# Five of the six sums of a causal mix made by adding DMAs from GpSimd's queue

## What was changed

For blocks 1 to 15, VectorE makes the seven products in five lots, which stand after the numerators of steps 1 to 5: products 0 and 1, then 2, 3, 4, and in the fifth lot 5 and 6. Sums 1 to 5 are DMAs from GpSimd's queue, each of one product tile (128 partitions x 768 float32, 384 KB) that is added into the running sum. A sum waits for its product and for the sum before it. A product from the third on writes into one of two tiles, and waits until the sum that read that tile has landed. The last sum, which also lays the heads out for the transposes, stays on VectorE, in step 6, and waits for sum 5. Block 0's mix is as before. The core of the diff (new semaphores are left out, and the old lots of the mix, which block 0 keeps in the same order):

```diff
+            def sums(b):
+                for k in range(1, K - 1):
+                    n = (b - 1) * SUMS + k - 1
+                    pool.wait_ge(s_prod, (b - 1) * K + k + 1)
+                    when(pool, s_summed, 16 * n)
+                    pool.dma_start(late_mixed, late_prod[k % 2], accum_op=ALU.add).then_inc(s_summed, 16)
+
+            late_mixed = late_g[:, edge[2]:edge[3]]
+            late_prod = [late_g[:, edge[4] + n * J * D:edge[4] + (n + 1) * J * D] for n in range(2)]
+            for b in range(1, NB):
+                sums(b)
+
 
...
+            def product(b, k, dst, done):
                 rows = xc[:, :].rearrange("p (r d) -> p r d", d=D)
-                lo, hi = MIX_LOTS[lot:lot + 2]
-                if lo == 0:
+                w = taps[:, bass.ds(b * J, J), :, k:k + 1].rearrange("p t h k -> p (t h) k")\
+                    .to_broadcast([P, J * H, G])
+                nc.vector.tensor_tensor(
+                    dst.rearrange("p j (h g) -> p j h g", g=G),
+                    rows[:, k:k + J, :].rearrange("p j (h g) -> p j h g", g=G),
+                    w.rearrange("p (t h) g -> p t h g", t=J), ALU.mult).then_inc(done, 1)
+
...
+            PRODUCTS = [[0, 1], [2], [3], [4], [5, 6]]
+
+            def products(b, lot):
+                if lot == 0:
                     dve.wait_ge(s_x, x_loaded(b))
...
+                for k in PRODUCTS[lot]:
+                    if k > 2:
+                        dve.wait_ge(s_summed, 16 * ((b - 1) * SUMS + k - 2))
+                    product(b, k, mixed[:, :, :] if k == 0 else prod[:, k % 2, :, :], s_prod)
+
+            def finish_mix(b):
+                dve.wait_ge(s_prod, b * K)
+                dve.wait_ge(s_summed, 16 * b * SUMS)
+                dve.wait_ge(s_t1, b)
+                last_sum(K - 1)
 
...
-                    if 0 < i < len(MIX_LOTS) and have(b + 1):
-                        mix(b + 1, i - 1)
+                    if 0 < i <= len(PRODUCTS) and have(b + 1):
+                        products(b + 1, i - 1)
+                    if i == STEPS - 2 and have(b + 1):
+                        finish_mix(b + 1)
```

More of the change, by code:

```diff
@@ L121, in causal_mix_then_two_ffn_kernel @@
         s_mix = sem("s_mix")
+        s_prod = sem("s_prod")
+        s_summed = sem("s_summed")
         s_attn = sem("s_attn")
@@ L234, in result @@
             return y2, y2s[:, :, :].rearrange("p j d -> p (j d)")
+        XLOADS = 1 + BATCH
+        SUMS = K - 2
         TAP_LOTS = [(0, J), (J, 2 * J), (2 * J, TPP)]
@@ L302, in _ @@
                                base=0, pattern=[[-1, P]], channel_multiplier=1).then_inc(s_ident, 1)
-        XLOADS = 1 + BATCH
+            def sums(b):
[8 more added lines that the diff above has]
+                sums(b)
         def x_loaded(b):
@@ L682, in _ @@
                     MIX.append(("mult", k + 2))
-            MIX_LOTS = [0, 3, 5, 7, 9, 11, len(MIX)]
-            def mix(b, lot):
+            def product(b, k, dst, done):
                 rows = xc[:, :].rearrange("p (r d) -> p r d", d=D)
-                lo, hi = MIX_LOTS[lot:lot + 2]
-                if lo == 0:
-                    dve.wait_ge(s_x, x_loaded(b))
[L690 to L716, removed]
@@ new lines, in product, with last_sum @@
+                w = taps[:, bass.ds(b * J, J), :, k:k + 1].rearrange("p t h k -> p (t h) k")\
[4 more added lines that the diff above has]
+                    w.rearrange("p (t h) g -> p t h g", t=J), ALU.mult).then_inc(done, 1)
+            def last_sum(k):
+                m = mixed[:, :, :].rearrange("p (c q) d -> p c q d", q=2)
+                v = prod[:, k % 2, :, :].rearrange("p (c q) d -> p c q d", q=2)
+                nc.vector.tensor_tensor(heads(attn), m[:, :, :, 0:P], v[:, :, :, 0:P], ALU.add).then_inc(s_attn, 1)
+                nc.vector.tensor_tensor(tails(attn), m[:, :, :, P:D], v[:, :, :, P:D], ALU.add).then_inc(s_attn, 1)
@@ new lines, in first_mix @@
+            def first_mix():
+                dve.wait_ge(s_x, x_loaded(0))
+                for op, k in MIX:
+                    if op == "mult":
+                        if k > 2:
+                            dve.wait_ge(s_mix, MIX.index(("add", k - 2)) + 1)
+                        product(0, k, mixed[:, :, :] if k == 0 else prod[:, k % 2, :, :], s_mix)
+                        continue
+                    need = max(MIX.index(("mult", k)), MIX.index(("mult", 0)), MIX.index(("add", k - 1)) if k > 1 else 0)
+                    dve.wait_ge(s_mix, need + 1)
+                    if k < K - 1:
+                        nc.vector.tensor_tensor(mixed[:, :, :], mixed[:, :, :], prod[:, k % 2, :, :], ALU.add)\
+                            .then_inc(s_mix, 1)
+                    else:
+                        last_sum(k)
@@ new lines, in _ @@
+            PRODUCTS = [[0, 1], [2], [3], [4], [5, 6]]
+            def products(b, lot):
+                if lot == 0:
+                    dve.wait_ge(s_x, x_loaded(b))
+                for k in PRODUCTS[lot]:
+                    if k > 2:
+                        dve.wait_ge(s_summed, 16 * ((b - 1) * SUMS + k - 2))
[5 more added lines that the diff above has]
+                last_sum(K - 1)
@@ L833, in _ @@
             taps_dve(0, True)
-            for lot in range(len(MIX_LOTS) - 1):
-                mix(0, lot)
+            first_mix()
             split_win_lo(0, 0)
```

## The computation

```python
w = softmax(weight_gen, axis=-1)                       # (2, 4096, 8 heads, 7 taps)
mix = np.einsum('bshk,bskhg->bshg', w, x_unf)          # x_unf: each token with the 6 before it
h = x @ w_in;  x = (h * (1.0 / (1.0 + np.exp(-h)))) @ w_out
h = x @ w_in2
P = a[0] + a[1] * h + a[2] * h**2 + a[3] * h**3
Q = 1.0 + abs(b[0]) * abs(h) + abs(b[1]) * h**2
out = (P / (Q + 1e-06)) @ w_out2
```

## Where the time went without the edit

| | |
|---|---|
| median of 3 runs | 1325.18 us (1325.07 to 1326.81) |
| span of the profiled execution | 1327.3 us |
| TensorE matmul busy | 1284.5 us, 97% |
| VectorE busy | 1193.9 us, 90% |
| ScalarE busy | 1009.5 us, 76% |
| GpSimd busy | 1.7 us |
| DMA, all queues | 31.46 MB, mean 24 GB/s |
| chain that ended last | PE 92%, ACT 3%, DVE 2%, issue 1%, DMA 1% |

### Its profile

The page is one execution under the profiler, slowest core; times in us unless marked ns, Lnnn a source line. Parts: engine busy times, 40 slices in busy tenths (PEclk is TensorE's granted clock), DMA queues, the critical chain, the costliest instruction groups (busy, mean ns, idle before and its releaser), DMA issues.

```text
span 1327.3 us, 18041 instructions
## 1 busy us (share of the span) xinstructions
PE 1284.5 (97%) x6848; PEld 1170.4 (88%) x6848; DVE 1193.9 (90%) x1149; ACT 1009.5 (76%) x1012; POOL 1.7 (0%) x8
## 2 busy tenths in 40 slices
PE   2999999999999999999999999999999999999888
PEld 2888999999999999999999999999999999999777
DVE  6979898989989899898999989899898999987997
ACT  3467877877877877877877877877877877878975
POOL 0000000000000000000000000000000000000000
PEclk9999999999999999999999999999999999999989
DMA  9400000000000000000000000000000000000000
GB/s 255 106 6 4 28 12 30 12 30 0 12 30 12 30 0 12 30 12 30 12 30 0 12 30 12 30 0 13 28 12 30 12 30 0 12 0 13 1 0 24
DMA packets 10373, 31.46 MB, mean 24 GB/s; under 512 B 1013, under 2 KB 5491, under 8 KB 9713
## 3 DMA queue, kind: packets, MB, share of 16 engines
q1 hardware_dynamic: 10352, 31.19, 7.6%
HBM read 24.89 MB, written 6.29 MB: 23 GB/s over the span
## 4 chain that ended last, share of the span: by engine, by line
PE 92%; ACT 3%; DVE 2%; issue 1%; DMA 1%; SPq 0%; DVEq 0%; ACTq 0%
PE y L350 48%; PE h L339 42%; DMA num<-in_moe_w_in_dram 1%; DVE den L654 1%; PE y L317 1%; PE h L317 0%; ACT inv L515 0%; ACT L482 0%; DVE num L637 0%; ACT num L500 0%; PE y L339 0%; ACT g L482 0%; DVE den L661 0%; DVE num L645 0%; PE y L319 0%
## 5 line engine op out<-in xcount | busy, mean ns | idle before, releaser
L350 PE MATMUL y<-wout,g 128*128 128x192 f32 x2048 | 353.6, 326 | 1.5 <-ACT g L482 1.5
L350 PEld LDWEIGHTS y<-wout,g 128*128 128x128 f32 x2048 | 338.0, 190 | 10.7 <-ACT g L482 1.9
L350 PE MATMUL y<-wout,num 128*128 128x192 f32 x1920 | 331.7, 326 | 1.7 <-DVE num L673 1.5
L350 PEld LDWEIGHTS y<-wout,num 128*128 128x128 f32 x1920 | 315.2, 190 | 2.4 <-DVE num L673 1.8
L482 ACT ACTIVATE g<-h 128x1024 f32<-128x1024 f32 x128 | 131.4, 1027 | 168.1 <-PE h L339 161.7
L637 DVE TENSOR_TENSOR num<-num,sq 128x1024 f32<-128x1024 f32 x128 | 156.4, 1222 | 68.2 <-ACT num L500 68.2
L339 PE MATMUL h<-x_a_hi,win_a_hi 128*128 128x512 f32 x504 | 176.8, 432 | 11.1 <-DVE num L645 6.0
L490 ACT ACTIVATE sq<-h 128x1024 f32<-128x1024 f32 x124 | 126.7, 1022 | 66.5 <-PE h L339 66.0
L661 DVE SCALAR_TENSOR_TENSOR den<-den,inv 128x1024 f32<-128x1024 f32 x127 | 150.0, 1218 | 27.7 <-ACT inv L520 27.7
L654 DVE SCALAR_TENSOR_TENSOR den<-sq,babs,den 128x1024 f32<-128x1024 f32 x128 | 163.6, 1278 | 1.7 <-ACT den L507 1.2
L645 DVE SCALAR_TENSOR_TENSOR num<-h,aneg,num 128x1024 f32<-128x1024 f32 x124 | 158.9, 1282 | 3.0
(11 more groups left out here) (82 smaller groups left out, 1043.3 us busy)
## 6 DMA issues: line engine op xcount, KB each, us to landing
late_g<-in_x_dram SPq DMA_DIRECT2D x14, 960.0 KB
out_dram<-y2s SPq DMA_DIRECT2D x15, 384.0 KB, 2.3
wout<-in_moe_w_out_dram SPq DMA_DIRECT2D x2, 1536.0 KB, 22.7
late_g<-in_weight_gen_dram SPq DMA_DIRECT2D x1, 1568.0 KB, 23.5
num<-in_moe_w_in_dram SPq DMA_DIRECT2D x1, 1024.0 KB, 10.6
num<-in_moe_w_in_dram SPq DMA_DIRECT2D x2, 512.0 KB, 14.7
den<-in_moe_w_in_dram SPq DMA_DIRECT2D x1, 1024.0 KB, 11.9
den<-in_moe_w_in_dram SPq DMA_DIRECT2D x2, 512.0 KB, 17.4
```

The costliest lines, as they stand in the source:

```text
L350: last = nc.tensor.matmul(y[:, j // 2, (j % 2) * D:(j % 2 + 1) * D], g[:, q * NT + j * P:q * NT + (j + 1) * P], wout[n][:, f, :], start=(f ...
```

## On the chip

The kernel needs nearly the same time, 0.46% more.

| | before | after |
|---|---|---|
| median of 9 runs | 1326.38 us (1325.0 to 1334.15) | 1333.27 us (1332.31 to 1337.34) |
| ratio | | 1.0046, 95% interval 1.0029 to 1.0064 |
| span of the profiled execution | 1327.3 us | 1335.3 us |

By the ratio the change makes the kernel slower by 0.46%; the two medians lie 6.9 us apart. The profiled execution after is the longest of its nine (the others span 1330.3 to 1332.6 us), so the two traces lie further apart than the medians, 8 us.

What follows compares the result with a forecast made beforehand. TensorE was taken to bound the kernel: 71 us taken from VectorE become idle time, and adding DMAs of 5 to 7 us fit under 8.8 us, adding no waits. Forecast 1325.5 us, 8 in 10 between 1322 and 1338.

Steps and rivals of the forecast that it cites:

- the direction: Whole kernel: faster by over 0.2% had chance 0.07, within 0.2% 0.62, slower by over 0.2% 0.31.
- TensorE sets the time in mid-kernel: Stretch of 80 us in mid-kernel: TensorE busy all 80.00 us, VectorE 73.14 us, so 71 us freed bring no gain.
- an adding DMA fits between two steps: Products 6 and last sum: an adding DMA, estimated at 5 to 7 us, stays under about 8.8 us, causing no new waits.
- a step is 9.75 us: Step length in the blocks where the change acts, from 19.49 us between the sums of two steps.
- The other side: Before product 6 and last sum, 15 blocks: adding DMAs of some 12 us, kernel near 1370 us; slower by over 0.2%: 0.31.
- 3 us a block: With adding DMAs of some 12 us, the next numerator and TensorE come late by some 3 us in each of 15 blocks.
- the steady part: Mid-kernel stretches and steps of 9.75 us, from which no new waits were expected; within 0.2% had chance 0.62.

## Afterwards

### Why the range held and the direction did not

**The main cause.** The kernel became 0.46% slower by the ratio (the medians are 1333.27 and 1326.38 us) because of 5 of the 75 adding DMAs, those of block 1. With block 1's sums put back on VectorE and the other 70 DMAs kept, the kernel took 1324.77 us, a ratio of 0.9985 (0.9968 to 1.0003) to the kernel before; with block 1's five DMAs alone it took 1335.0 us, a ratio of 1.0066 (1.0045 to 1.0087). So the five cost some 8.5 us. Block 1 is mixed in the first pass of the loop, in which TensorE has only the first layer to work on. There VectorE made products 4 and 5 back to back and then stood still for 3.40 and 3.56 us, while sums 4 and 5 went one after the other through DMAs of 3.9 us each. TensorE reached the transposes of block 1 and idled 4.86 us. With those two sums on VectorE the idle time was 0.65 us and the kernel took 1328.03 us, a ratio of 1.0014 (0.9998 to 1.003), so sums 4 and 5 account for 5.2 of the 8.5 us. The other 3.3 us are left to sums 1 to 3. The DMA of sum 1 took 11.05 us beside the weight loads, and VectorE stood still for 3.73 us; by which way this reaches TensorE stays open, since in the one trace with these three alone as DMAs of block 1 TensorE idled only those 0.65 us ahead of the transposes.

**What held: TensorE sets the time in mid-kernel, so VectorE's freed time buys nothing there.** The prediction said that 71 us taken from VectorE would become idle time. VectorE's busy time fell by 66 us (0.88 us a sum, where the prediction took 0.95), and TensorE was busy for 80.00 of 80 us in the middle stretches before and after.

**What held: an adding DMA fits between two steps.** The prediction allowed 8.8 us from a product to the landing of its sum and estimated 5 to 7 us. From issue to landing it took 3.9 us, and after the first pass VectorE never waited for one. The Trainium skill, in "DMA: Bandwidth & Descriptors", section "Anatomy of one DMA — SWDGE (gpsimd) path", gives a DMA of GpSimd's queue a fixed 2.0 us and its bytes at 436 GB/s; for 384 KB that would be an estimate of 2.9 us. The trace has 3.9 us for the adding form, and the measurement decides.

**What failed: "a step is 9.75 us", taken from mid-kernel and used for all 15 blocks.** In the first pass a step of TensorE takes 4.88 us, and VectorE, which makes up the taps of the later blocks there, is behind TensorE: it put no time at all between products 4 and 5. So the distance in which a DMA was to hide, 8.8 us, was not there for one block of fifteen. The rows that would have told it were in the trace of before: in the first pass the sums of block 1 stand back to back from 57.00 to 62.75 us, and TensorE's transposes of that block start at 63.08 us. So any delay of VectorE beyond 63.08 - 62.75 = 0.33 us had to reach TensorE there. Two sums of 0.95 us that become two DMAs of 3.9 us, with the gaps up to their issue, lengthen that piece from 5.8 to 10.8 us.

**The other side was named with the right mechanism and the wrong place.** The forecast's way to a slower kernel was that VectorE stands before product 6 and before the last sum, and TensorE comes late. That is what happened, but not since a DMA takes 12 us in each of 15 blocks, at a cost of some 45 us in all: at 3.9 us it happened in one block, and the kernel lost 7 us. (The prediction's 3 us a block do not follow from its own numbers: 60 us less the 49 us there, less 4.75 us of freed time, would be some 6 us.) A chance of 0.62 for no difference over 0.2% rested on the steady part alone. That 1333.27 us lies between 1322 and 1338 us is therefore in part luck: the slower side of the range was argued with slow DMAs in every block, and the loss came from a block that the prediction did not look at.

**A second term that the forecast lacked: the clock.** After the idle 4.86 us TensorE's granted clock was 0.68 over 5 us (0.50 in the first 3.2 us of them), and the transposes with the 16 products behind them took 4.7 us in place of 3.5 us. With block 1's five DMAs alone it idled 4.55 us there, and the clock was 0.66 over 5 us. After an idle time of 0.65 us, with two sums back on VectorE, the clock stayed at 1.00. The Trainium skill, in "TensorE: Matmul & The Clock Gate", section "What's actually happening", says that an idle array falls back to 1.2 GHz; the trace agrees, with 0.68 as the mean of a stretch that has both levels in it. The idle time and the slower work make 4.86 + 1.2 = 6.1 us of the 8.1 us by which the two traces lie apart at block 2. The clock also fell once elsewhere in the early part of either trace, at 50 us after the change and at 105 us before it, so how much of the distance between the medians the clock has is not shown.

**A gain that the forecast denied, and that is small.** In the second pass VectorE is full, and a step of TensorE that waits for a gate idled 1.96 us before the change, 1.97 us with only block 1's sums as DMAs, and 1.22, 1.21 and 1.20 us in the three kernels whose block 2 uses adding DMAs. That is 0.75 us, once. Whether it shows in the time is open: kernels that differ in blocks 2 to 15 alone lie 1.6 us (1326.33 and 1324.77) and 1.7 us (1335.0 and 1333.27) apart, both in favour of the DMAs, but the ratio of 0.9985 has 1 within its interval, and the intervals of the other pair overlap.

### What to carry to other kernels

Moving work to a longer path with slack is safe only where the slack is, and the first pass of a pipelined loop can have another step length than the middle (4.88 against 9.75 us here): check it on its own, with the consumer's start against the producer's end; the last pass, where no sum is left here, may be worth the same look. A sum that goes through a DMA hides behind other work of VectorE; two such sums in a row with nothing between them are paid in full. Here it would have been enough to leave the first looped block as it was, which brought the time back to that of before (1324.77 us); no gain was shown by it, because the engine that was relieved did not set the time.

### What the runs showed that was not expected

- A DMA that adds 128 x 768 float32 from one SBUF tile into another took 3.9 us from issue to landing, only 1.4 to 1.6 us more than the plain store of the same size (2.3 us before, 2.5 us after), and it took GpSimd 0.86 us to issue. Beside the weight loads it took 10.7 to 11.8 us in three traces.
- The adding DMAs did not slow VectorE or TensorE down: the mean numerator instruction took 1224 ns after and 1222 ns before, and TensorE's stretches of 80 us stayed full with five adding DMAs in each.
- An idle time of 4.86 us cost TensorE a quarter as much again in a lower clock (1.2 us; 1.4 us after 4.55 us of idle time with block 1's five DMAs alone).
